# Preparing expert weights one routing step ahead, and routing the last step in two halves

### Which function is being tuned?

```python
w = softmax(weight, axis=-1)                       # 8 heads x 7 taps, causal
out = einsum('hk,bskhg->bshg', w, unfold(x_pad))   # a 7-tap convolution along the sequence
x = out.reshape(14336, 192)

def moe(x, w_gate, w1, w2):                        # layer 1; layer 2 also multiplies by
    logits = x @ w_gate                            # sigmoid(x @ w_output_gate)[expert]
    e_idx = argmax(logits, axis=1)
    gate_w = softmax(logits)[arange(N), e_idx]
    for e in range(8):
        mask = e_idx == e
        h = maximum(x[mask] @ w1[e], 0)
        out[mask] = gate_w[mask, None] * (h @ w2[e])
```

### Which lines change?

The weights of expert n are now scaled and their low halves written in step n, where it was step n+1; the magnitude scan of expert n+1 is done in step n, after the low halves of the rows of step n. For that the first expert is loaded before the loop, in front of the wait for the convolution's band, and scanned and scaled before VectorE's first step. SyncE stores expert n-1 and loads expert n+1 in its turn n (it was n-2 and n). GpSimd reduces the magnitudes of expert n+1 in step n, after the scatter of step n-1; in the last step it reduces none. The last step's rows are routed in two halves of eight blocks: each half has its own PSUM bank (5 and 4), its own choice, ranks, places and its own signal to GpSimd, so that the scatter of the first eight blocks waits only for the first half. The counts that later waits use grow by one (`PLACED`). `choose`, `exp_arguments`, `factor`, `place` and `ranks` get an offset `w0`, else they are unchanged.

```diff
@@ -283,14 +285,15 @@
         LAST = (NT - 1, (NT - 1) // 2, 0)
         assert NT % 4 == 3 and E + 1 < QUADS and STEPS == E and SPB == 2
 
-        def logit_bank(nwins, C, at_col):
-            return bank[RB][:, at_col:at_col + nwins * 2 * C].rearrange("p (w a c) -> p w a c", a=2, c=C)
-
-        def rank_bank(nwins, at_col):
-            return bank[RB][:, at_col:at_col + (nwins + 1) * E].rearrange("p (w e) -> p w e", e=E)
+        def logit_bank(nwins, C, at_col, b=RB):
+            return bank[b][:, at_col:at_col + nwins * 2 * C].rearrange("p (w a c) -> p w a c", a=2, c=C)
+
+        def rank_bank(nwins, at_col, b=RB):
+            return bank[b][:, at_col:at_col + (nwins + 1) * E].rearrange("p (w e) -> p w e", e=E)
 
         LA, RA = 0, G * 2 * E
         LP, RP = 3 * T // 2, 0
+        HALF_BANK = (RB, 4)
 
         def pair_wins(p):
 
...
@@ -346,18 +349,20 @@
                 sp.dma_start(gst[:, 0, m, :], w[0:P, :]).then_inc(small_loaded, 16)
                 sp.dma_start(gst[0:DB, 1, m, :], w[P:D, :]).then_inc(small_loaded, 16)
                 sp.dma_start(gst[DB:P, 1, m, :], w[P:D, :]).then_inc(small_loaded, 16)
+            for part in range(2):
+                load_stage(sp, 0, 0, 0, stage_loaded[0], part)
             sp.wait_ge(band_loaded, 16)
             for n in range(STEPS):
                 if n + 1 < STEPS:
                     windows(n + 1)
-                if n >= 2:
+                if n >= 1:
                     for part in range(2):
-                        store_image(sp, n - 2, n - 2, 0, n % 2, image_stored[n % 2], part)
-                for part in range(2):
-                    load_stage(sp, n, 0, n % 2, stage_loaded[n % 2], part)
-            for e in (STEPS - 2, STEPS - 1):
-                for part in range(2):
-                    store_image(sp, e, e, 0, e % 2, image_stored[e % 2], part)
+                        store_image(sp, n - 1, n - 1, 0, (n - 1) % 2, image_stored[(n - 1) % 2], part)
+                if n + 1 < STEPS:
+                    for part in range(2):
+                        load_stage(sp, n + 1, 0, (n + 1) % 2, stage_loaded[(n + 1) % 2], part)
+            for part in range(2):
+                store_image(sp, STEPS - 1, STEPS - 1, 0, 1, image_stored[1], part)
             sp.wait_ge(consts, 1)
             for l in range(2):
                 sp.dma_start(rows[l][E * CAP:ROWS, :].rearrange("(p j) c -> p j c", j=J), padrow[:, :, :]).then_inc(dump_stored, 16)
...
@@ -448,7 +453,8 @@
             def step(n, b, q):
                 if late(n, 1):
                     scatter_step(n - 1)
-                weight_maxima(n, q)
+                if n + 1 < STEPS:
+                    weight_maxima(n + 1, 1 - q)
 
             def weight_maxima(j, slot):
                 pool.wait_ge(wmax_ready, j + 2)
...
@@ -459,11 +465,15 @@
                 pool.wait_ge(index_ready, n + 1)
                 pool.sem_inc(pool_turn, 1)
                 for w in range(G):
+                    if n == STEPS - 1 and w == HG:
+                        pool.wait_ge(index_ready, n + 2)
+                        pool.sem_inc(pool_turn, 1)
                     nc.gpsimd.indirect_dma_start(
                         rows[0][:, :], bass.IndirectOffsetOnAxis(idxa[0:WIN, n % SLOTS, w:w + 1], 0),
                         rowa[n % SLOTS][0:WIN, w, :], None, bounds_check=ROWS - 1,
                         oob_is_err=False).then_inc(scat_a[2 * (n % SLOTS) + w // (G // 2)], 16)
 
+            weight_maxima(0, 0)
             steps(pool, step)
             scatter_step(STEPS - 1)
             for i in range(2 * SLOTS):
...
@@ -551,11 +561,8 @@
                         last = copy(conv[0:WIN, r * CONVW:(r + 1) * CONVW, 2 * i * GROUP:2 * (i + 1) * GROUP].rearrange("p w (h c) -> p h w c", c=GROUP),
                                     bank[i][0:WIN, 0:2 * CONVW * GROUP].rearrange("p (h w c) -> p h w c", h=2, c=GROUP))
                     last.then_inc(conv_out, 1)
-                    if r == 0 and late(n, 2):
-
-                        stored = b * 32 - 32 if late(n, 4) else None
-                        for part in range(2):
-                            weights_hi(n - 2, q, image_stored[q], stored, part)
+                    if r == 0 and late(n, 1):
+                        step_weights(n - 1)
                 if not late(n, 1):
                     gate_hi()
                 if late(n, 1):
...
@@ -577,24 +584,29 @@
                     last = copy(rowa[n % SLOTS][0:WIN, ws, :].bitcast(f16)[:, :, 0:D], xs[0:WIN, ws, :])
                 last.then_inc(hi_ready, 1)
 
+            def step_weights(e):
+                stored = e // 2 * 32 if e >= 2 else None
+                for part in range(2):
+                    weights_hi(e, e % 2, image_stored[e % 2], stored, part)
+
             def transposes_out(n, r):
 
                 act.wait_ge(rT_done, n * RTR + r + 1)
                 copy(rT[:, r % 2, :, 0:RT * WIN],
                      bank[YB + r % 2][:, :].bitcast(f16)[:, 0:3 * RT * WIN].rearrange("p (c w) -> p c w", c=3)).then_inc(rT_out, 1)
 
-            def step_exps(n):
+            def step_exps(n, w0=0, nw=G):
                 act.wait_ge(exp_in, n + 2)
-                nc.scalar.activation(ex[0:WIN, :, 0:E], sh[0:WIN, :, 0:E], ACT.Exp).then_inc(exp_out, 1)
+                nc.scalar.activation(ex[0:WIN, w0:w0 + nw, 0:E], sh[0:WIN, w0:w0 + nw, 0:E], ACT.Exp).then_inc(exp_out, 1)
 
             steps(act, step)
-            for part in range(2):
-                weights_hi(STEPS - 2, 0, image_stored[0], (B - 1) * 32, part)
-            for r in range(RTR):
+            step_weights(STEPS - 1)
+            for r in range(RTR - 2):
                 transposes_out(STEPS - 1, r)
-            step_exps(STEPS - 1)
-            for part in range(2):
-                weights_hi(STEPS - 1, 1, image_stored[1], (B - 1) * 32, part)
+            step_exps(STEPS - 1, 0, HG)
+            for r in range(RTR - 2, RTR):
+                transposes_out(STEPS - 1, r)
+            step_exps(STEPS, HG, HG)
             act.wait_ge(image_stored[0], B * 32)
 
             for l in range(2):
...
@@ -712,12 +724,16 @@
                     pe.wait_ge(gate_ready, 1)
                     pe.wait_ge(consts, 2)
 
+                halves = n == STEPS - 1
+
                 def round_logits(r):
                     pe.wait_ge(rT_out, n * RTR + r + 1)
                     for i in range(RT):
                         w = r * RT + i
-                        last = logits(logit_bank(G, E, LA)[0:WIN, w, :, :],
-                                      lambda c: rT[:, r % 2, c, i * WIN:(i + 1) * WIN], 0, 1)
+                        o = logit_bank(HG, E, LA, HALF_BANK[w // HG])[0:WIN, w % HG, :, :] if halves else logit_bank(G, E, LA)[0:WIN, w, :, :]
+                        last = logits(o, lambda c: rT[:, r % 2, c, i * WIN:(i + 1) * WIN], 0, 1)
+                    if halves and r == RTR // 2 - 1:
+                        last.then_inc(logit_done, 1)
                     return last
 
                 pe.wait_ge(lo_ready, n + 1)
...
@@ -732,16 +748,22 @@
                         pe.wait_ge(rank_read, n)
                     if r:
                         round_logits(r - 1)
+                    if halves and r == RTR - 3:
+                        half_ranks(0)
                 round_logits(RTR - 1).then_inc(logit_done, 1)
 
             def step_ranks(n):
                 pe.wait_ge(choice_ready, n + 1)
                 ranks(WIN, G, RA).then_inc(rank_done, 1)
 
+            def half_ranks(h):
+                pe.wait_ge(choice_ready, STEPS + h)
+                ranks(WIN, HG, RA, h * HG, HALF_BANK[h]).then_inc(rank_done, 1)
+
             steps(pe, step)
             step_ranks(STEPS - 2)
             step_logits(STEPS - 1)
-            step_ranks(STEPS - 1)
+            half_ranks(1)
 
             for l in range(2):
                 def hidden(t, k, s, c):
...
@@ -973,6 +995,19 @@
                 else:
                     V.scalar_tensor_tensor(split[:, slot, W2L:WCOL], stage[:, slot, 2 * F:SCOL], winv[:, slot, 1:2], split[:, slot, W2H:W2L],
                                            ALU.mult, ALU.subtract).then_inc(wlo_ready, 1)
+
+            def half_choose(h):
+                w0 = h * HG
+                dve.wait_ge(logit_done, STEPS + h)
+                choose(WIN, HG, logit_bank(HG, E, LA, HALF_BANK[h])[0:WIN, :, :, :], False, w0)
+                link(V.tensor_scalar(ps[0:WIN, w0:w0 + HG], p2[0:WIN, 1, w0:w0 + HG], gsc[0:WIN, 0:1], None, ALU.mult))
+                exp_arguments(WIN, HG, False, None, w0)
+
+            def half_place(h):
+                w0, slot = h * HG, (STEPS - 1) % SLOTS
+                factor(WIN, HG, 1, False, STEPS + 1 + h, rowa[slot][0:WIN, w0:w0 + HG, MF:MF + 1], w0)
+                dve.wait_ge(rank_done, STEPS + h)
+                place(WIN, HG, rank_bank(HG, RA, HALF_BANK[h]), None, idxa[0:WIN, slot, w0:w0 + HG], w0).then_inc(index_ready, 1)
 
             def step_choose(n, q):
```

(71 more changed lines are left out.)

### What did one profiled run look like?

How to read it: one execution, slowest core, us unless ns; L and a number is a source line. 1 busy time by engine, 2 the same in 40 slices (tenths; PEclk the granted TensorE clock), 3 DMA queues, 4 the chain that set the end, 5 groups by cost and what they waited for, 6 DMA issues and landing times.

```text
span 1443.2 us, 37821 instructions
## 1 busy us (share of the span) xinstructions
PE 1261.2 (87%) x13162; PEld 1171.5 (81%) x13162; DVE 858.7 (59%) x2329; ACT 637.6 (44%) x1126; POOL 453.4 (31%) x465
## 2 busy tenths in 40 slices
PE   2876852599999799999999994799999999999998
PEld 2766742498988788899999993799999999999997
DVE  3788877178888688887777776333333333333332
ACT  3675762145444355554444442233333333333332
POOL 1377767213322323322222223122222222222222
PEclk9666555699999899999999997899999999999999
DMA  8387765737474746653414221551334334214520
GB/s 240 110 268 243 247 210 193 205 86 197 111 213 118 210 134 197 187 148 91 146 39 111 74 45 46 154 149 47 99 96 143 100 95 129 65 47 129 167 47 18
DMA packets 203110, 193.10 MB, mean 134 GB/s; under 512 B 147183, under 2 KB 179595, under 8 KB 196914
## 3 DMA queue, kind: packets, MB, share of 16 engines
q1 hardware_dynamic: 176352, 127.72, 32.6%
q0 software_dynamic: 24512, 62.66, 13.9%
q10 hardware_dynamic: 2194, 2.06, 0.4%
HBM read 101.38 MB, written 68.97 MB: 118 GB/s over the span
## 4 chain that ended last, share of the span: by engine, by line
PE 65%; DVE 11%; DMA 10%; issue 7%; ACT 3%; SPq 2%; POOL 1%; POOLq 0%; DVEq 0%; ACTq 0%
PE bank L665 63%; DMA stage<-in_moe_w 8%; DVE split L974 2%; DVE hl L1058 1%; PE bank L670 1%; DVE split L971 1%; DVE wam L956 1%; ACT split L538 1%; DMA xT<-rows 1%; DVE rowab L896 1%; POOL rows L462 1%; DVE xsl L891 1%; ACT rowt L516 1%; SPq L305 1%; SPq L304 1%
## 5 line engine op out<-in xcount | busy, mean ns | idle before, releaser
L665 PE MATMUL bank<-xT,wslot 128*128 128x256 f16 x5040 | 606.7, 275 | 51.3 <-DMA xT<-rows 51.3
L1058 DVE SCALAR_TENSOR_TENSOR hl<-bank,hh 128x512 f16<-128x512 f32 x504 | 344.0, 690 | 409.1 <-ACT hh L605 383.8
L665 PEld LDWEIGHTS bank<-xT,wslot 128*128 128x128 f16 x5040 | 491.0, 99 | 106.9 <-DMA xT<-rows 51.4
L665 PE MATMUL bank<-wslot,hh 128*128 128x192 f16 x4032 | 527.6, 247 | 27.3 <-DVE hl L1058 27.1
L665 PE MATMUL bank<-wslot,hl 128*128 128x192 f16 x2016 | 498.4, 247 | 0.0
L605 ACT ACTIVATE hh<-bank 128x512 f16<-128x512 f32 x504 | 300.9, 597 | 429.9 <-PE bank L665 425.6
L665 PEld LDWEIGHTS bank<-wslot,hh 128*128 128x128 f16 x4032 | 364.0, 98 | 39.3 <-DVE hl L1058 32.2
L504 POOL DMA_INDIRECT out_tokens<-y,idxt x126 | 122.6, 973 | 415.4 <-ACT y L616 393.4
L477 POOL DMA_INDIRECT rows<-rowt,idxp x126 | 142.6, 1131 | 270.6 <-DVE idxp L948 239.8
L665 PEld LDWEIGHTS bank<-wslot,hl 128*128 128x128 f16 x2016 | 198.2, 98 | 0.2
L616 ACT ACTIVATE y<-bank,tf 128x192 f32<-128x192 f32 x252 | 91.9, 415 | 203.7 <-PE bank L665 203.7
(11 more groups left out here) (137 smaller groups left out, 857.4 us busy)
## 6 DMA issues: line engine op xcount, KB each, us to landing
wslot<-image SPq DMA_DIRECT2D x32, 1024.0 KB, 5.3
wslot<-image SPq DMA_DIRECT2D x32, 768.0 KB, 7.3
image<-split SPq DMA_DIRECT2D x8, 1024.0 KB, 4.2
image<-split POOLq DMA_DIRECT2D x8, 1024.0 KB, 4.2
xw<-in_x SPq DMA_DIRECT2D x4, 1536.0 KB, 11.9
stage<-in_moe_w SPq DMA_DIRECT2D x8, 768.0 KB, 10.5
image<-split SPq DMA_DIRECT2D x8, 768.0 KB, 5.8
stage<-in_moe_w POOLq DMA_DIRECT2D x8, 768.0 KB, 9.7
```

What stands on the lines that cost most here:

```text
L665: return nc.tensor.matmul(o, a, b_, start=start, stop=stop, skip_group_check=True)
L1058: V.scalar_tensor_tensor(hl[:, c, :], bank[c][:, :], 0.0, hh[:, c, :], ALU.max, ALU.subtract).then_inc(hl_out, 1)
```

### How fast was the old version?

| | |
|---|---|
| time, median of 3 runs | 1447.61 us (1443.6 to 1449.32) |
| time of the profiled execution | 1444.77 us |
| its span | 1443.2 us |
| TensorE busy over the span | 87% |
| VectorE busy over the span | 59% |
| GpSimd busy over the span | 31% |
| stretch 140 to 180 us: busy PE, DVE, ACT, POOL | 29.79, 35.67, 26.10, 29.72 us of 40 |
| the same stretch: granted clock, DMA share, GB/s | 0.62, 0.72, 227 |
| load of an expert's weights to `stage`, issue to landing | 10.5 us (768 KB part) |

### What happened to the run time?

Change in run time: -0.61%.

The kernel takes 1438.39 us where it took 1447.69 us (medians of 10 runs each): the ratio is 0.9939, with a 95% interval of 0.9924 to 0.9955, so between 6.5 and 11.0 us are gained. The forecast was 1440.6 us and a gain of 7.0 us.

A forecast was written before the change was run, and what follows sets the result against it. With VectorE's weight wait gone, GpSimd was to bound the step at about 24.0 us; 5.6 us from the earlier last batch and 1.5 us within it start the second part about 7 us earlier: 1440.6 us, range 1434.5 to 1447.

The forecast's parts named there:

- The main cause: VectorE's wait for weights, 3.26 us in the sixth step, goes once the 3.4 us of low halves stand ahead of it.
- The step: Each of the eight steps: VectorE falls from 26.3 to about 23.3 us, GpSimd bounds it at about 24.0, before 25.6.
- GpSimd's own sum: GpSimd per step: a 16-scatter batch of 22.65 us, about 23.8 with reduction and wake-up; bound about 24.0 us.
- The start: First expert's scan (4.0 us), reduction and scaling precede VectorE's first step; first scatter near 63.7 us instead of 57.63.
- The last batch: Last batch of scatters on GpSimd starts at 63.7 + 7 x 24.0 - 0.5 = 231.2 us, against 236.85: 5.6 us gained.
- The last batch's length: Last batch on GpSimd meets fewer large VectorE instructions: 1.5 us more gained.
- The sum: Untouched second part starts about 7 us earlier, at 263 us: 1447.6 - 7 = 1440.6 us.
- The last step in two halves: Halves bring nothing by themselves: GpSimd is still on the batch before when the first half's indices are there.
- The way to slower: Denser traffic lands weights 2.5 us later per step; step near 25.9, late start unpaid, 1452 us; slower by over 0.5%: 0.05.

### Why was the prediction right, and where its terms were off?

**The main cause, as forecast.** The kernel is 9.3 us faster (interval 6.5 to 11.0) because VectorE no longer stands still once a step for an expert's weights that are still on their way: the low halves of the rows, 3.4 us of work, were moved in front of that wait. Before, they stood inside a ring that set the step: load of the weights, scan, low halves of the rows, low halves of the weights, and only then the next load. With this move alone in the old kernel, no preparation ahead and no halves, the time was 1436.34 us, against 1449.02 for the kernel before in the same comparison, and the batches of scatters started 23.8 us apart. With the whole change they start 23.9 us apart, before it 25.6. The changed kernel without this move was not run. The wait itself went from 16.9 us to 1.0 us in the stretch from 60 to 220 us.

**The step, forecast 24.0 us: right in size, half right in its reason.** The forecast said that VectorE alone would need 23.3 us and that GpSimd bounds the step, with a batch of 22.65 us, about 1.15 us for the reduction and the wake-up behind it, and 0.2 us more. Measured were 23.94 us per batch, and VectorE alone, in the step from 149.20 us without its wait of 0.73, needs 23.26. But 1.94 us more work per batch on GpSimd made the five intervals in the middle, 24.04 us on average in the changed kernel, only 0.8 us longer, and 1.73 us more on VectorE made them 0.9 us longer. In the changed kernel the two mostly take turns in waiting: in one step VectorE waits 1.24 us for GpSimd's reduction, in another GpSimd waits 0.94 us for indices. Both engines bound the step.

GpSimd's own sum came out by luck. From the start of the reduction to the next batch it takes 0.5 us, not 1.15, where the indices are ready, and the profile before had a turn that showed it:

```profile
80.74 0.94 POOL L462 DMA_INDIRECT rows<-rowab,idxa  x1 [0.30 <-issue]
81.70 0.34 POOL L456 PARTITION_ALL_REDUCE wmx<-wam  x1
82.20 0.96 POOL L462 DMA_INDIRECT rows<-rowab,idxa  x1 [0.16 <-issue]
```

What made up for it is that the batches, counted to the start of the reduction as in the forecast, are longer than 22.65 us in every second step (23.54 and 23.95 us), 0.4 us on average over the five in the middle, and that idle time for indices remained, 0.5 us on average.

**The start, forecast 6 us later: 8.3 us.** The first scatter came at 65.97 us, not at 63.7. The scan and scaling of the first expert (from 28.04 to 33.15 us, 5.1 us) were in the sum. What was not: the first expert's load, issued ahead of SyncE's wait for the convolution's band (the 448 KB matrix that TensorE multiplies with), holds back that band, which TensorE got 7.0 us after its issue instead of 3.7. The convolution and all behind it began 3.7 us later. With the load moved behind the wait TensorE began at 13.27 us as before, the first scatter came at 63.00 us, near the forecast 63.7, and the time fell to 1434.18 us.

**The last batch, forecast to start at 231.2 us: 233.54.** This is the 2.3 us of the start and nothing else: the seven intervals were forecast at 167.5 us in sum and measured at 167.57, so near only because the terms above cancel.

**The last batch's length, forecast 1.5 us shorter: 2.5 us.** It took 22.1 us before (236.85 to 258.98) and 19.6 after (233.54 to 253.18), because the low halves of the last expert's weights are written before it (213.00 to 217.08 us); before the change they fell into it (238.56 to 242.63 us), where two scatters took 2.36 and 1.43 us instead of 0.94, 1.9 us of the 2.5.

**A term that was missing.** Behind the last scatter GpSimd waited 3.62 us for the landing before and 1.82 after. In the 10 us up to the end of that scatter, the DMA engines were 97% busy before the change and are 24% busy after it: the last expert is stored, and the first weights are loaded, at 215 and 236 us instead of 225 to 243 and 255 us. In the old kernel with the order alone changed the share was 1.08 and the wait 4.81 us. In all four variants of the changed kernel the share in these 10 us was 0.24 to 0.30 and the wait 1.82 us again. Beside the old kernel with the order alone changed, preparing one step ahead gives back 3.0 us here and 2.1 us in the last batch (19.64 us, not 21.73), of the 7.5 us by which its first scatter is later. That the traffic is the cause of the longer landing is read from these traces; it was not varied by itself.

**The sum.** The 2.3 us that the start took beyond the forecast were made up by 1.0 us in the last batch and 1.8 us in the landing, a term that the forecast did not have: the second part begins at 262.74 us, where 263 was forecast, and 270.26 before. That these cancel is luck. The medians show 9.3 us rather than the 7.5 us of the two profiles. The rest is within the interval and was not traced to anything; the second part takes 1174.2 us in the one profile and 1172.9 in the other.

**The last step in two halves, forecast to bring nothing: right.** With the last step routed whole the time was 1438.64 us (ratio 0.9928, where the changed kernel has 0.9939), and the last scatter was issued 1.0 us later although the first one was already 1.6 us late. GpSimd is busy with the batch before until 233.5 us, and the indices of the first half are there at 222.5, those of the whole step (in the kernel without halves) 5.4 us before its last batch starts.

**The way to slower did not come.** It asked for weights that land 2.5 us later under denser traffic. DMA carried 247 GB/s between 60 and 220 us instead of 232. In the sixth step the weights were there 16.05 us after the step began, 1.1 us later than the 15.0 before; the longest wait for them was 0.73 us.

### What carries over to other kernels?

When an engine waits once per iteration for a transfer, first look for work of the same iteration, already possible, that stands behind the wait: one moved call alone did here what the same move together with a deeper pipeline did, whose prologue (the first expert's preparation ahead of the loop) cost 8 us; even with the prologue's load put behind the band's, the time was 1434.18 us beside 1436.34, which the intervals don't tell apart. Take the size of the gain from the next engine in the loop: of the 3.3 us that VectorE waited in a step, the step gave back less than 2 us. Price the prologue with its traffic too: a load that is issued early can hold back what the first instruction waits for, as the band here. Splitting the last piece to start its consumer earlier is worth nothing while that consumer still has a batch to finish.

### What did the runs show of the hardware?

A scatter of 112 rows takes GpSimd 0.94 us and the next follows 0.30 us later, but not beside VectorE's instructions that read two tensors from SBUF. In the changed kernel, while VectorE writes the low halves of the rows (90.00 to 93.41 us) and of the weights (97.26 to 101.34 us), GpSimd's timeline shows:

```profile
90.76 1.27 POOL L471 DMA_INDIRECT rows<-rowab,idxa  x1 [0.30 <-issue]
92.33 1.89 POOL L471 DMA_INDIRECT rows<-rowab,idxa  x1 [0.30 <-issue]
94.53 0.94 POOL L471 DMA_INDIRECT rows<-rowab,idxa  x1 [0.30 <-issue]
...
98.28 2.15 POOL L471 DMA_INDIRECT rows<-rowab,idxa  x1 [0.30 <-issue]
100.73 1.43 POOL L471 DMA_INDIRECT rows<-rowab,idxa  x1 [0.30 <-issue]
```

Between the two groups VectorE scans the weights (93.33 to 97.27 us, one input) and the scatters are back at 0.94 us. A batch beside these instructions takes 22.65 us (89.50 to 112.15), one without them 19.64. The Trainium skill, "SBUF — State Buffer", section "SBUF: two separate sides", says that VectorE and GpSimd have one pair of ports in common, held for the whole instruction, which a VectorE instruction with two SBUF inputs takes against a GpSimd instruction that reads SBUF. By that rule these four scatters wait, and the trace agrees for these long instructions: 3.0 us per batch. It shows the wait on GpSimd alone: VectorE's two instructions for the low halves of the rows take 1.22 and 2.28 us here as in the first step, before any scatter. And VectorE's instructions of 0.3 us with two inputs from SBUF, as at 108.14 us, lengthen no scatter: the ones from 102.46 us on all take 0.94 us.

The 448 KB band was there 3.7 us after its issue in the kernel before, and 7.0 us after it in the changed kernel, where an expert's 1.75 MB are issued in the same microseconds (9.66 to 12.02 us) on another engine's queue; with that load behind it, it was 3.7 us again. In the changed kernel the DMA engines are 68% busy from 9.6 to 13.3 us and full (share 1.08) from 13.3 to 17.0 us, when the band lands; in the kernel before, which has it at 13.27 us, they are 47% busy in the first of the two.
